# Pooled attention and two MLPs in one kernel: probabilities transposed on VectorE, attention products in tiles of 32 rows, and products of ones in the opening

## What was changed

The transposes on TensorE, the copy behind them and the identity matrix go. VectorE transposes the normalized probabilities of a step itself, in blocks of 32x32, in one instruction; for that the 72 keys of a head are padded with zeros to 96. The scores are made in groups of 32 tokens, each product a tile of 64 rows and 32 columns of the array; head pair pr lands on partitions 32*pr to 32*pr+31. They alternate between two pairs of PSUM banks. The product with v is split by keys into chunks of 32, 32 and 8, each a tile of 32 rows (8 in the last) and 64 columns, added up in PSUM. The v input is padded and laid out to match; it is loaded and reduced in three pieces a batch, not four. The first tile's attention is done in two halves of 256 tokens, in PSUM banks 4 to 7. In the opening TensorE does 18 products of a 128x128 tile of ones ahead of the first scores and 36 behind the second.

```diff
 def make_order():
     o = [("kred", 0, p) for p in range(PAIRS)] + [
-        ("vred", 0, 0), ("score", 0), ("vred", 0, 1), ("norm", 0), ("score", 1), ("turn", 0), ("vred", 0, 2),
-        ("vred", 0, 3), ("norm", 1), ("high", 0), ("low", 0), ("attend", 0), ("turn", 1), ("attend", 1), ("score", 2),
-        ("high", 1), ("low", 1), ("norm", 2), ("high", 2)]
+        ("vred", 0, 0), ("warm", 18), ("score", 0), ("score", 1), ("warm", 36), ("norm", 0), ("norm", 1), ("vred", 0, 1), ("vred", 0, 2),
+        ("high", 0), ("low", 0), ("attend", 0), ("high", 1), ("low", 1), ("high", 2)]
...
+    after_l1 = [[("score", 2), ("score", 3), ("high", 3), ("norm", 2)], [("high", 4), ("norm", 3)], [("high", 5)],
+                [("high", 6)], [("attend", 1)], [("high", 7)]]
...
-        after_l1 = [step(a), [], step(a + 1), [], step(a + 2), []]
-        after_l2 = [step(a + 3), [], [("attend", SUB + t)], []]
+        after_l1 = [[("score", a), ("score", a + 1), ("norm", a)], [("norm", a + 1)], [],
+                    [("score", a + 2), ("score", a + 3), ("norm", a + 2)], [("norm", a + 3)], []]
+        after_l2 = [[], [("attend", t + 2)], [], []]
...
             def score(n):
...
-                for pr in range(PAIRS):
-                    for odd in range(2):
-                        half = slice(odd * D, (odd + 1) * D)
-                        for row, rows, b in parts_of(n):
-                            mm = pe.matmul(psum[row:row + rows, 4 + odd, pr * KEYS:(pr + 1) * KEYS],
-                                           q_t[half, n % QSLOTS, pr, row:row + rows], k_pooled[half, b % 2, pr, :],
-                                           start=True, stop=True)
+                for g in range(GROUPS):
+                    b = (n * P + g * BLK) // S
+                    for pr in range(PAIRS):
+                        for odd in range(2):
+                            half = slice(odd * D, (odd + 1) * D)
+                            mm = pe.matmul(scores_of(n)[pr * BLK:(pr + 1) * BLK, odd, g, :],
+                                           q_t[half, n % QSLOTS, pr, g * BLK:(g + 1) * BLK],
+                                           k_pooled[half, b % 2, pr, :], start=True, stop=True)
...
-            def turn(n):
...
-                for s in range(H):
-                    for part in range(2):
-                        rows = slice(part * D, (part + 1) * D)
-                        mm = pe.transpose(psum[0:KEYS, 6 + part, s * D:(s + 1) * D],
-                                          probs[rows, n % 2, s, :], ident[rows, rows])
-                mm.then_inc(probs_turned, 1)
...
             def attend(n):
...
-                            for start, stop, b in batches_of(lo, hi):
-                                mm = pe.matmul(ps[odd * D:(odd + 1) * D, i, start - lo:stop - lo],
-                                               v_pooled[:, b % 2, h, :],
-                                               probs_t[:, (start - first) // D:(stop - first) // D, slot_of(h), :],
-                                               start=True, stop=True)
+                for start, stop, b in batches_of(lo, hi):
+                    for c in range(3):
+                        keys = min(BLK, KEYS - c * BLK)
                         for odd in range(2):
+                            for pr in range(PAIRS):
+                                rows = slice(pr * BLK, pr * BLK + keys)
+                                mm = pe.matmul(psum[odd * D:(odd + 1) * D, 4 + pr, start - lo:stop - lo],
+                                               v_pooled[rows, b % 2, c, odd, :],
+                                               turned[rows, (start - first) // BLK:(stop - first) // BLK, odd, c, :],
+                                               start=c == 0, stop=c == 2)
...
+            def keep_warm(n):
+                for _ in range(n):
+                    pe.matmul(psum[:, 0, 0:P], ones[:], ones[:], start=True, stop=True)
...
-            def copy_probs(n):
...
             def normalize(n):
...
+                nc.vector.transpose(turned[:, n % SUB * GROUPS:(n % SUB + 1) * GROUPS].rearrange("p g o c i -> p (g o c i)"),
+                                    probs[:, n % 2].rearrange("p h k -> p (h k)")).then_inc(turned_ready, 1)
```

More of the change, by code:

```diff
@@ L33 @@
 LAG = 3
+BLK = 32
+KPAD = 3 * BLK
+GROUPS = P // BLK
 SMALL_SQ = 0.25 * 0.25
@@ L63 @@
 LAST_STEP = [(b * S - 1) // P for b in range(1, B + 1)]
-ATTENDS = [(n * P, n * P + P) for n in range(SUB)] + [(t * TB, t * TB + TB) for t in range(1, NT)]
+ATTENDS = [(0, HALF), (HALF, TB)] + [(t * TB, t * TB + TB) for t in range(1, NT)]
 def products_until(t, pair=PAIRS - 1):
-    return SUB + PAIRS * (t - 1) + pair + 1 if t > 0 else SUB
+    return PAIRS * (t + 1) + pair + 1
 def batches_of(lo, hi):
@@ L80, in chunks_of, with product_of @@
     return slice(i, i + 1) if kind == "late" else slice(3 * i, min(3 * i + 3, MC2))
-def slot_of(h):
-    return (h % 2) * PAIRS + h // 2
+def product_of(n):
+    return next(i for i, (lo, hi) in enumerate(ATTENDS) if lo <= n * P < hi)
 def make_order():
     o = [("kred", 0, p) for p in range(PAIRS)] + [
-        ("vred", 0, 0), ("score", 0), ("vred", 0, 1), ("norm", 0), ("score", 1), ("turn", 0), ("vred", 0, 2),
-        ("vred", 0, 3), ("norm", 1), ("high", 0), ("low", 0), ("attend", 0), ("turn", 1), ("attend", 1), ("score", 2),
-        ("high", 1), ("low", 1), ("norm", 2), ("high", 2)]
+        ("vred", 0, 0), ("warm", 18), ("score", 0), ("score", 1), ("warm", 36), ("norm", 0), ("norm", 1), ("vred", 0, 1), ("vred", 0, 2),
+        ("high", 0), ("low", 0), ("attend", 0), ("high", 1), ("low", 1), ("high", 2)]
     waiting = []
@@ L101, in then, with fill @@
                 waiting.extend([[("kred", b, 0), ("kred", b, 1)], [("kred", b, 2), ("kred", b, 3)]])
[L102 to L107, removed]
+            if e[0] == "attend" and 2 <= e[1] < B:
+                waiting.extend([[("vred", e[1], 0), ("vred", e[1], 1)], [("vred", e[1], 2)]])
+    def fill():
         if waiting:
@@ L112, in l1 @@
         then(("l1", t, m, lo, hi), ("h1", t, m, lo, hi))
[L114 to L118, removed]
     def split(*pieces):
@@ L123, in make_order @@
     waiting.extend([[("kred", 1, 0), ("kred", 1, 1)], [("kred", 1, 2), ("kred", 1, 3)],
-                    [("vred", 1, 0), ("vred", 1, 1)], [("vred", 1, 2), ("vred", 1, 3)]])
+                    [("vred", 1, 0)], [("vred", 1, 1)], [("vred", 1, 2)]])
+    after_l1 = [[("score", 2), ("score", 3), ("high", 3), ("norm", 2)], [("high", 4), ("norm", 3)], [("high", 5)],
+                [("high", 6)], [("attend", 1)], [("high", 7)]]
     for m in range(MC1):
         l1(0, m, 0, HALF)
[L127 to L132, removed]
+        then(*after_l1[m])
+        if m > 1:
+            fill()
     for t in range(NT):
         a = 4 * t + 4
-        after_l1 = [step(a), [], step(a + 1), [], step(a + 2), []]
-        after_l2 = [step(a + 3), [], [("attend", SUB + t)], []]
+        after_l1 = [[("score", a), ("score", a + 1), ("norm", a)], [("norm", a + 1)], [],
+                    [("score", a + 2), ("score", a + 3), ("norm", a + 2)], [("norm", a + 3)], []]
+        after_l2 = [[], [("attend", t + 2)], [], []]
+        if t == 0:
+            after_l2 = [[], [], [("attend", t + 2)], []]
         if t == NT - 1:
@@ L147, in make_order @@
             l1(t, m, HALF if t == 0 else 0, TB)
-            slot(*after_l1[m])
+            then(*after_l1[m])
+            if m in (2, 5):
+                fill()
         for c in range(KC1):
             then(("l2", t, c))
-            slot(*after_l2[c])
+            then(*after_l2[c])
+            fill()
     assert not waiting
@@ L156 @@
 ORDER = make_order()
-USES, BANK_USES, BANK_OF_X, X_AFTER, AFTER_X, _at = {}, [0] * 4, {}, {}, {}, 0
-_held = {}
+USES, BANK_USES, _at = {}, [0] * 4, 0
 for _e in ORDER:
[L163 to L166, removed]
     if _e[0] in ("l1", "l2"):
@@ L175 @@
 L1_NUMBER = {e: i for i, e in enumerate(e for e in ORDER if e[0] == "l1")}
-for _kind, _count in (("score", STEPS), ("turn", STEPS), ("attend", len(ATTENDS))):
+for _kind, _count in (("score", STEPS), ("norm", STEPS), ("attend", len(ATTENDS))):
     assert [e[1] for e in ORDER if e[0] == _kind] == list(range(_count))
@@ L209, in overlay @@
             return made
-        (ident, shift_col), = overlay([("ident", [P, P], F32), ("shift_col", [P, 8], F32)])
+        (shift_col, ones), = overlay([("shift_col", [P, 8], F32), ("ones", [P, P], F32)])
         (w123_raw,), (w123,), (w_in_raw,), (w_in_s, out_stage) = overlay(
@@ L226, in fused_attention_mlps @@
             ("q_t", [P, QSLOTS, PAIRS, P], F32),
-            ("k_raw", [P, 2, KEYS, POOL], F32), ("v_raw", [KEYS, 2, 2, D, POOL], F32),
+            ("k_raw", [P, 2, KEYS, POOL], F32), ("v_raw", [P, 2, 2, D, POOL], F32),
             ("k_pooled", [P, 2, PAIRS, KEYS], F32),
-            ("v_pooled", [KEYS, 2, H, D], F32), ("probs", [P, 2, H, KEYS], F32),
```

(132 more changed lines are left out.)

31 lines of the change are left out of this document (10 added, 21 removed).

## The computation

```python
B, H, S, D = 8, 8, 576, 64          # 4608 tokens, 512 wide; pool = 8, so 72 keys per head
k_p = k.reshape(B, H, 72, 8, D).mean(axis=3)
v_p = v.reshape(B, H, 72, 8, D).mean(axis=3)
scores = np.matmul(q, k_p.transpose(0, 1, 3, 2)) / np.sqrt(D)
attn = softmax(scores)               # over the 72 keys; the sum has 1e-9 added
x = np.matmul(attn, v_p)             # (B, H, S, D), then laid out as 4608 x 512
h = np.maximum(np.maximum(x @ w1, x @ w2), x @ w3)   # 512 -> 768
x2 = h @ w_out                                       # 768 -> 512
u = x2 @ w_in                                        # 512 -> 2048
out = (u - np.tanh(u)) @ w_out2                      # 2048 -> 512
```

## Baseline

| | |
|---|---|
| median of 3 runs | 1506.88 us |
| profiled execution, own time | 1505.33 us |
| its span in the profile | 1503.5 us |
| TensorE busy | 1479.4 us (98%) |
| VectorE busy | 887.8 us (59%) |
| ScalarE busy | 542.3 us (36%) |
| GpSimd busy | 24.7 us (2%) |
| TensorE busy in 0 to 50 us / 50 to 100 us / 100 to 560 us | 31.8 / 49.5 / 460 us |
| VectorE busy in 100 to 560 us | 214.4 us |

### Profiler output for the unedited kernel

How to read it: one execution, slowest core, us unless ns; L and a number is a source line. 1 busy time by engine, 2 the same in 40 slices (tenths; PEclk the granted TensorE clock), 3 DMA queues, 4 the chain that set the end, 5 groups by cost and what they waited for, 6 DMA issues and landing times.

```text
span 1503.5 us, 19684 instructions
## 1 busy us (share of the span) xinstructions
PE 1479.4 (98%) x7784; PEld 1221.2 (81%) x7784; DVE 887.8 (59%) x1432; ACT 542.3 (36%) x920; POOL 24.7 (2%) x25
## 2 busy tenths in 40 slices
PE   5999999999999999999999999999999999999999
PEld 4988888888888787878888888888887888888887
DVE  6755353534444443334776776767666676766666
ACT  3432222222222222233544444444443444444433
POOL 1500000000000000000000000000000000000000
PEclk9999999999999999999999999999999999999999
DMA  9312120301111100042201010000101000010000
GB/s 310 118 55 73 34 86 29 92 28 60 60 57 48 37 29 15 15 164 74 84 1 57 1 56 1 28 28 0 56 0 58 0 28 29 0 57 1 28 1 28
DMA packets 33694, 72.43 MB, mean 48 GB/s; under 512 B 3152, under 2 KB 3152, under 8 KB 33616
## 3 DMA queue, kind: packets, MB, share of 16 engines
q1 hardware_dynamic: 33616, 71.32, 14.5%
HBM read 52.43 MB, written 18.87 MB: 47 GB/s over the span
## 4 chain that ended last, share of the span: by engine, by line
PE 94%; DVE 3%; DMA 1%; ACT 1%; issue 0%; SPq 0%; DVEq 0%; ACTq 0%
PE psum L546 28%; PE psum L605 25%; PE psum L588 25%; PE psum L560 10%; PE psum L528 2%; PE psum L486 2%; PE psum L500 1%; DMA v_first<-in_v 0%; DVE v_pooled L790 0%; DMA v_raw<-in_v 0%; DVE k_pooled L777 0%; DVE g L885 0%; DMA k_first<-in_k 0%; DVE poly L896 0%; DVE poly L900 0%
## 5 line engine op out<-in xcount | busy, mean ns | idle before, releaser
L546 PE MATMUL psum<-x,w 128*128 128x512 f32 (+1 forms) x2160 | 455.7, 372 | 0.5 <-DVE best L838 0.5
L546 PEld LDWEIGHTS psum<-x,w 128*128 128x128 f32 x2160 | 377.3, 190 | 69.4 <-DVE best L838 0.7
L605 PE MATMUL psum<-w_out_s,g 128*128 128x512 f32 x1728 | 415.5, 390 | 2.3 <-issue 1.4
L605 PEld LDWEIGHTS psum<-w_out_s,g 128*128 128x128 f32 x1728 | 324.3, 188 | 70.6 <-issue 1.8
L724 ACT ACTIVATE u_sq<-psum 128x512 f32<-128x512 f32 x144 | 86.1, 598 | 427.6 <-PE psum L588 427.6
L896 DVE SCALAR_TENSOR_TENSOR poly<-poly,u_sq 128x512 f32<-128x512 f32 x144 | 99.7, 692 | 237.5 <-ACT poly L732 237.5
L588 PE MATMUL psum<-x_odd,w_in_s 128*128 128x512 f32 x960 | 230.0, 390 | 0.0
L588 PEld LDWEIGHTS psum<-x_odd,w_in_s 128*128 128x128 f32 x960 | 180.3, 188 | 37.3
L588 PE MATMUL psum<-x_even,w_in_s 128*128 128x512 f32 x768 | 184.5, 390 | 0.0
L588 PEld LDWEIGHTS psum<-x_even,w_in_s 128*128 128x128 f32 x768 | 144.2, 188 | 29.9
L560 PE MATMUL psum<-h,w_mid_s 128*128 128x512 f32 x648 | 153.3, 393 | 0.0
(11 more groups left out here) (48 smaller groups left out, 768.9 us busy)
## 6 DMA issues: line engine op xcount, KB each, us to landing
q_t<-in_q SPq DMA_DIRECT2D x36, 256.0 KB, 2.8
x_scratch<-x_stage SPq DMA_DIRECT2D x36, 256.0 KB, 2.0
out<-out_stage SPq DMA_DIRECT2D x36, 256.0 KB, 2.1
k_raw<-in_k SPq DMA_DIRECT2D x28, 288.0 KB, 3.0
v_raw<-in_v SPq DMA_DIRECT2D x28, 288.0 KB
x_raw_odd<-x_scratch SPq DMA_DIRECT2D x5, 1024.0 KB, 5.0
w_raw<-in_w SPq DMA_DIRECT2D x6, 768.0 KB, 13.1
x_raw_even<-x_scratch SPq DMA_DIRECT2D x4, 1024.0 KB, 5.1
```

Source lines behind the costliest of these rows:

```text
L546: mm = pe.matmul(psum[:, bank, 0:hi - lo], w123[:, m, ws, n, c, :], x[:, xs, c, lo:hi], start=(c == 0 and ws + xs == 0), stop=(c == KC1 - ...
L605: mm = pe.matmul(psum[:, j, :], g[:, m % 4, gs, j * P:(j + 1) * P], w_out_s[:, m, ws, :], start=(m == 0 and gs + ws == 0), stop=(m == MC2 ...
```

## Forecast, written ahead of the run

The prediction took TensorE to bound the first 560 us. Transposes -16, scores +2, attention products -6 and opening -7 summed to -27 us, giving 1480 us, with a range of 1464 to 1496 us.

## On the chip

The kernel now needs 2.5% less time.

The kernel after takes 1469.21 us (median of 4 runs, 1467.41 to 1470.12), the kernel before 1505.80 us in the same comparison. The ratio is 0.975, with a 95% interval of 0.973 to 0.9769: about 37 us less, where 27 were forecast.

What follows compares the result with a forecast made beforehand.

Steps and rivals of the forecast that it cites:

- Bound by TensorE, VectorE hides its transposes: First 560 us: TensorE has no idle time from 100 us on; VectorE, under half busy, should hide its new transposes.
- Transposes, -16 us: Steady part: each step's transposes take 0.47 us of TensorE; removing about 34 behind the opening saves 16 us.
- Scores, +2 us likeliest: Steady part: 64 narrow products at 12 to 20 ns replace 16 a step; -7 to +10 us over 35 steps.
- Attention product, -6 us: Product with v: three times the products, eight side by side, 3/4 of 3.7 us a tile; likeliest -6 us.
- The fear that row tiles wouldn't overlap at all, for +66 us: Attention products: 32-row tiles don't overlap, +66 us over nine tiles, about 1550 us; a slower kernel was given 0.08.
- Opening, -7 us: Before the steady part: an earlier layer 1, products of ones and a wait that goes, together -7 us.
- the wait of 2.88 us for the third normalizing: Opening: TensorE's wait of 2.88 us for the third normalizing was to go.
- The 2 us of an earlier start: Opening: layer 1, at 27.12 us before, starts about 2 us earlier, with three reductions of v for four.
- The 2 us of the ones: Opening: products of ones keep the clock up, speeding layer 1's first 36 products and those behind by an estimated 2 us.

## Afterwards

### Why the prediction was right, and where its sum was not

The kernel got 36.6 us faster (ratio 0.975, 0.973 to 0.9769; 27 us were forecast, inside the stated range of 1464 to 1496 us). **The main cause is that TensorE, which has no idle time in the steady tiles, no longer transposes the probabilities.** With 16 unused transposes a step put back on TensorE and nothing taken from VectorE, the kernel took 1488.5 us, 19.3 us more. By the rows before and after, the transposes are 16.7 of the 34.4 us gained by the start of the second MLP. That the forecast's sum came as near as it did is partly luck: the scores and a term that it lacked gave more than it said, and the opening gave less.

- **Bound by TensorE, VectorE hides its transposes: right.** A transpose of a step costs VectorE 0.98 us, and in the steady tiles TensorE waits for nothing. The forecast thought that this part of the kernel ends near 560 us; it ended at 713.5 us, which changed no term.
- **Transposes, -16 us: right.** 34 groups of 0.47 to 0.58 us leave TensorE behind the start of layer 1, 16.7 us together. Put back in front of the narrow scores they cost 0.59 us a step.
- **Scores, +2 us likeliest: the sign was wrong.** The forecast took 12 to 20 ns for one narrow product from the 21 ns of a 64x64 one and settled in the middle. It measured 1.59 us / 128 = 12.4 ns for a recorded product, so a step took 0.80 us and not 1.00: -4.9 us over the steps (-3.6 us from the second tile on, -1.3 us in the first). Making the scores in products 128 columns wide again cost 3.8 us. On the full array a product of ones with 128 columns took 115 ns (72 in 8.30 us), from which 72 columns would take an estimated 65 ns alone. By this estimate the wide score products, at 62 ns each, hardly overlapped, while about five of the narrow ones ran at once.
- **Attention product, -6 us: right.** 3.65 us a tile became 2.83 us on average, which makes -7.0 us with the first tile. This hangs on the loop order. With successive products kept in the same 32 rows of the array it took 5.33 us a tile, more than the form before, and the kernel 1492.0 us. The Trainium skill, page "TensorE: Matmul & The Clock Gate", section "The mechanism", says that a weight load overlaps a running product only when its row group differs; the trace agrees in direction, but by an estimate from the 115 ns above products in one row group still ran about four deep. The fear that row tiles wouldn't overlap at all, for +66 us, was groundless.
- **Breaks: a term that the forecast lacked, about -4 us.** Scores now come in pairs and the transposes have no place of their own, so attention interrupts the layer products three times a tile, not five. From the second tile on, eight times the 65.28 us that a tile of layer products takes without attention, and the attention groups' own time, leave 8.5 us unaccounted before and 5.2 us after, about 0.24 us for each of 35 and 21 breaks. Scores moved apart again, with no work added, cost 0.32 us a break (4.4 us for 14). The Trainium skill, page "TensorEngine Tiling (Array Packing)", section "Key Properties", says that a change of tiling mode drains TensorE; the time around each break fits that, though no run separated the drain from other costs of a break.
- **Opening, -7 us: about -2 us.** By the second tile the kernel is 8.0 us ahead, but six transposes (2.9 us), shorter attention products (1.3 us), scores (1.3 us) and fewer breaks of the layer products (0.5 us) fill most of that. What is left is TensorE's idle time between the start of layer 1 and the second tile, 1.16 us in place of 3.34 us; the wait of 2.88 us for the third normalizing did go. The 2 us of an earlier start didn't come (27.25 us against 27.12). The forecast had the padded v only as something that gives a little back, but v's first reduction stands ahead of the scores' maximum in VectorE's list, and with pieces of 512 KB in place of 288 KB it waited 3.61 us for its data and not 1.29 us. With that reduction moved behind the normalizing, layer 1 started at 23.80 us and the kernel took 1466.6 us. The 2 us of the ones didn't come in full either: without them the kernel took 1469.7 us, and they are worth 0.5 to 1.5 us. TensorE idles 5.4 us behind them, its granted clock falls to 0.50 (1.2 GHz) between 20 and 22 us and is still there when layer 1 starts, whose first 36 products took 6.21 us, against 5.76 us before.

The measured terms together: transposes -16.7 us, scores -4.9, attention -7.0, breaks -3.7 (all that remains in the layer products), idle -2.2, and layer 1 starts 0.1 later, which makes the 34.4 us by the start of the second MLP. So the forecast was right in direction and range by its largest term; scores and breaks gave about 11 us more than it said, and the opening about 5 us less.

The clock of the stretches around the start of layer 1 in the kernel after (columns: TensorE, weight loads, VectorE, ScalarE, GpSimd busy, granted clock, DMA share, GB/s):

```profile
18.00:20.00 2.00, 0.00 (x0) 0.00 (x0) 1.90 (x5) 0.00 (x0) 0.00 (x0) 1.00 1.06 418
20.00:22.00 2.00, 0.00 (x0) 0.00 (x0) 1.97 (x3) 0.00 (x0) 0.00 (x0) 0.69 1.01 407
22.00:24.00 2.00, 0.64 (x16) 0.55 (x24) 2.00 (x3) 0.00 (x0) 0.00 (x0) 0.50 1.00 409
...
28.00:30.00 2.00, 2.00 (x12) 2.00 (x11) 1.23 (x2) 2.00 (x2) 0.00 (x0) 0.50 1.04 390
30.00:32.00 2.00, 2.00 (x15) 2.00 (x15) 0.63 (x1) 0.57 (x2) 1.71 (x2) 0.75 1.04 386
```

The clock falls in the idle time that begins at 17.9 us and comes back only between 30 and 32 us, well into layer 1.

### What to carry to other kernels

Where the profile shows TensorE without idle time, count its time alone: work moved to a half-idle engine was here a gain of its whole length, though the other engine took twice as long over it. Small products paid here because successive ones go to different tiles of the array in both directions; write the loop so that the row strip changes fastest, and put groups of another tiling side by side so that the large products are broken up less often. Before counting on an earlier start, walk the waiting engine's list in order: one early entry that waits for a load holds everything behind it, and a padded layout can make that load come later.

### What the runs showed of the hardware that wasn't expected

- With eight narrow tiles in rotation a recorded product of 72 moving columns took 12.4 ns (128 in 1.59 us), against 21 ns with four tiles of 64x64; a float32 product of the program is two recorded ones, so 24.8 ns. The Trainium skill, page "TensorEngine Tiling (Array Packing)", section "Instruction Overhead", states an overhead of about 60 cycles for each product, which at 2.4 GHz is an estimate of 25 ns by that page. The trace agrees if products of the program are counted, and shows half of it for recorded ones.
- A float32 transpose of 128x768 in blocks of 32x32 took VectorE 978 ns, against 783 ns for the multiplication of 128x576 ahead of it.
- A granted clock of 1.00 at the start of a trace doesn't say that TensorE runs at full speed. In the run without ones it is 1.00 throughout, yet the attention product at 23.91 us took 2.87 us, as long as at a granted 0.50, and 1.55 us later for the same products. In the openings the length of known products is the better sign.
